# Reading two mixers' first-layer weights as plain fp32 sums and splitting them in the ring, on one Trainium2 core

## The chip, the cores and the metric

The kernel runs on one core of one Trainium2 chip. The metric is device time in microseconds (us) of one execution. The kernel before ran three times.

## What is computed

```
# attention: batch 8, 8 heads, 576 tokens, head size 64; x: [8, 576, 512]
q_s = softmax(q, axis=-1);  k_s = softmax(k, axis=tokens)
x = q_s @ (k_s^T @ v)
# first mixer (tokens, then channels, 512 -> 1536 -> 512)
u = x + (relu(x^T @ w_tok1) @ w_tok2)^T
y = u + relu(u @ w1b) @ w2b
# second mixer (512 -> 2048 -> 512)
out = y + relu(layernorm(y) * g @ w1c) @ w2c
```

## The kernel before

**Precision.** All matrices are fp32. An operand is split in two fp32r halves, `hi` (a rounded copy) and `lo` (the rest), and each product is three matmuls: hi by hi, lo weights by hi, hi weights by lo (L1131 to L1133). The channel mixers use Winograd's form of a 2 by 2 block product: seven products of sums of blocks instead of eight. The weights' sums are made once by the kernel and read many times.

**Three stages.** Phase A runs eight batches (`step(i, later)`): softmaxes, `product_kv`, the token mixer, and the store of u to HBM. Stage B is the channel mixer with w1b and w2b, stage C the one with w1c and w2c; each runs over five groups of tokens (462 or 456 columns twice), so there are ten positions `pos`, 0 to 4 in B and 5 to 9 in C.

**Calls and entries.** A position of B has three calls with w1 (`c.j` = 0, 1, 2) of seven products (p = 0 to 6) and one call with w2 of seven products of three entries each: 42 entries. A position of C has four calls with w1 and one with w2 with four entries per product: 56 entries. An entry is one 512 KB piece of split weight sums, 12 matmuls. Entry n lies in slot n % 4 of `w_ring`; its load (`load_entry`, L359, issued by SP in order with all other loads and stores) waits until entry n - 4 has been used. Product p waits for the eviction of product p - 2 (`take`: ScalarE for p = 0, 1, 2, 6 at L650, VectorE for p = 3, 4, 5 at L950). ScalarE also applies `relu` (L656) to products 4 and 5 after VectorE's take.

**Units.** The weight sums are prepared in 28 units (12 for B: 6 of w1b, 6 of w2b; 16 for C). For a unit GpSimd issues two loads (`load_unit`, L416 and L417), makes four sums (`sum_unit`, L423 to L428), ScalarE makes hi (`hi_unit`, L550), GpSimd (in phase A) or VectorE (later, L841, in two parts) makes lo, and GpSimd issues the 1,792 KB store to `ws_dram` (`store_unit`, L447). Units 0 to 7 are prepared in and right after phase A; the others at fixed entries of B, listed in `HI_AT` (unit 8 at entry 2, then 5, 8, 12, 27, 36, then five per position). Position 0's w2 entries 21, 22 and 23 may load only when the units below 8, below 10 and below 12 are stored.

**The normalisation.** During the first three w1 calls of positions 4 to 8, `norm` prepares the next position's input for stage C in steps bound to products: at j = 1, p = 4 ScalarE makes `s_hi` (L687), at p = 5 VectorE makes `s_lo` (L1043), and after p = 6 TensorE runs the four matmuls of `moment` (L1280, L1281) on them.

**The values.** `load_v` (L289) loads a batch's v in five DMAs of 512-byte runs into a tile whose rows hold 128 values and a one (129 columns). `product_kv` waits for all five.

## Time and profile before

| | us |
|---|---|
| median of three runs | 1572.3 |
| lowest and highest | 1562.66, 1573.31 |
| profiled execution | 1563.69 |
| its span | 1561.9 |

The profiled execution's time is 1.8 us over its span, and it stands 8.6 us under the median of the runs. In the profile TensorE is busy in 94% of the span, VectorE in 69%, ScalarE in 45%, GpSimd in 20%; matmul ends are modelled, so the distance between starts says more than busy time. PE is TensorE, DVE VectorE, ACT ScalarE, POOL GpSimd, SP the queue that issues most DMAs.

### The profile page before, as it was taken

The page shows a single profiled execution, that of the slowest core. Times are in us where ns is not written, and L with a number is a line of the kernel's source. Part 1 is how long each engine was busy: PE and PEld are TensorE (multiplying, and loading weights), DVE is VectorE, ACT ScalarE, POOL GpSimd, SP SyncE. Part 2 cuts the span into 40 slices and gives each one's busy share as a digit, 9 for nine tenths or more (in the row PEclk, how much of TensorE's full clock was granted, in tenths as well). Part 3 has the DMA queues.
Part 4 walks back from the last instruction along what each step waited for, and adds up shares of the span by engine and source line. Part 5 has one row for each costly group of instructions (what it writes and reads, how often), then busy time and mean ns, then how long its engine had stood idle before and what let it go on. Part 6 is the DMA issues. An engine that isn't in the chain of part 4 may idle for free.

```text
span 1561.9 us, 19837 instructions
## 1 busy us (share of the span) xinstructions
PE 1472.2 (94%) x7584; PEld 1322.4 (85%) x7584; DVE 1076.6 (69%) x1165; ACT 698.2 (45%) x844; POOL 309.0 (20%) x315
## 2 busy tenths in 40 slices
PE   6999896898999999899989999999999999999998
PEld 5988885787888887788878888888888888889998
DVE  7987876397486486496696687568657856872276
ACT  5656654352453453352452453344345424532342
POOL 6587785323303312300000000000000000000000
PEclk9999998899999999999999999999999999999999
DMA  7899985989989989979658767766876687667766
GB/s 241 256 306 296 299 282 202 403 318 366 354 291 379 372 294 362 352 288 317 240 184 300 248 209 266 249 247 219 275 243 228 237 277 244 211 219 256 251 214 199
DMA packets 150334, 429.28 MB, mean 275 GB/s; under 512 B 14240, under 2 KB 43488, under 8 KB 150240
## 3 DMA queue, kind: packets, MB, share of 16 engines
q1 hardware_dynamic: 132768, 361.94, 67.6%
q0 software_dynamic: 17472, 66.07, 11.8%
q8 instruction: 61, 1.00, 0.3%
q14 instruction: 33, 0.27, 0.1%
HBM read 348.26 MB, written 79.69 MB: 274 GB/s over the span
## 4 chain that ended last, share of the span: by engine, by line
PE 74%; DMA 10%; DVE 7%; issue 3%; SPq 2%; POOL 2%; ACT 2%; DVEq 0%; ACTq 0%; POOLq 0%
PE ps L1131 24%; PE ps L1133 23%; PE ps L1132 23%; DMA w_ring<-w_scratch_B 6%; DMA vt<-v 2%; SPq L289 2%; DMA qt<-q 1%; DVE o_lo L980 1%; DVE x_lo L834 1%; PE ps L1155 1%; DMA w_op<-w2b 1%; PE ps L1166 1%; DVE q_sum L761 1%; POOL q_lo L464 0%; DVE h L950 0%
## 5 line engine op out<-in xcount | busy, mean ns | idle before, releaser
L1131 PE MATMUL ps<-x_hi,w_ring 128*128 128x462 f32 (+1 forms) x980 | 369.2, 377 | 44.1 <-issue 15.1
L1131 PE MATMUL ps<-o_hi,w_ring 128*128 128x462 f32 (+1 forms) x980 | 367.4, 375 | 9.6 <-DVE o_lo L980 7.9
L1133 PE MATMUL ps<-x_hi,w_ring 128*128 128x462 f32 (+1 forms) x980 | 366.7, 374 | 0.0
L1132 PE MATMUL ps<-x_lo,w_ring 128*128 128x462 f32 (+1 forms) x980 | 366.7, 374 | 0.0
L1132 PE MATMUL ps<-o_lo,w_ring 128*128 128x462 f32 (+1 forms) x980 | 364.8, 372 | 0.0
L1133 PE MATMUL ps<-o_hi,w_ring 128*128 128x462 f32 (+1 forms) x980 | 364.6, 372 | 0.0
L671 ACT CAST o_hi<-h 128x924 fp32r<-128x924 f32 (+1 forms) x210 | 202.3, 963 | 254.8 <-PE ps L1133 225.0
L980 DVE TENSOR_TENSOR o_lo<-h,o_hi 128x924 fp32r<-128x924 f32 (+1 forms) x210 | 240.8, 1150 | 61.2 <-ACT o_hi L671 61.2
L1131 PEld LDWEIGHTS ps<-x_hi,w_ring 128*128 128x128 f32 x980 | 186.2, 190 | 74.3 <-issue 31.2
L1131 PEld LDWEIGHTS ps<-o_hi,w_ring 128*128 128x128 f32 x980 | 185.1, 189 | 40.1 <-issue 17.5
L950 DVE TENSOR_TENSOR h<-ps,h 128x924 f32<-128x924 f32 (+1 forms) x90 | 100.6, 1117 | 163.5 <-PE ps L1133 163.1
L1132 PEld LDWEIGHTS ps<-x_lo,w_ring 128*128 128x128 f32 x980 | 186.8, 191 | 20.6
L1133 PEld LDWEIGHTS ps<-x_hi,w_ring 128*128 128x128 f32 x980 | 186.0, 190 | 20.6
L1133 PEld LDWEIGHTS ps<-o_hi,w_ring 128*128 128x128 f32 x980 | 185.0, 189 | 20.6
L1132 PEld LDWEIGHTS ps<-o_lo,w_ring 128*128 128x128 f32 x980 | 185.1, 189 | 20.0
L650 ACT ACTIVATE h<-ps 128x924 f32<-128x924 f32 (+1 forms) x120 | 112.8, 940 | 194.9 <-PE ps L1133 194.9
L656 ACT ACTIVATE h<-h 128x924 f32<-128x924 f32 (+1 forms) x60 | 58.5, 976 | 188.3 <-DVE h L950 188.3
L992 DVE TENSOR_TENSOR res<-ps,res 128x924 f32<-128x924 f32 (+1 forms) x70 | 78.1, 1115 | 54.1 <-PE ps L1133 54.1
L834 DVE TENSOR_TENSOR x_lo<-xn,x_hi 128x924 fp32r<-128x924 f32 (+1 forms) x70 | 80.9, 1166 | 32.3 <-ACT x_hi L566 32.1
L566 ACT CAST x_hi<-xn 128x924 fp32r<-128x924 f32 (+1 forms) x70 | 66.3, 957 | 17.5 <-DVE xn L820 8.1
L671 ACT CAST o_hi<-last_pair 128x924 fp32r<-128x924 f32 (+1 forms) x35 | 33.8, 965 | 45.3 <-PE ps L1133 45.3
L980 DVE TENSOR_TENSOR o_lo<-last_pair,o_hi 128x924 fp32r<-128x924 f32 (+1 forms) x35 | 39.2, 1119 | 15.5 <-ACT o_hi L671 15.5
(140 smaller groups left out, 1831.3 us busy)
## 6 DMA issues: line engine op xcount, KB each, us to landing
w_ring<-w_scratch_C SPq DMA_DIRECT2D x280, 512.0 KB, 3.8
w_ring<-w_scratch_B SPq DMA_DIRECT2D x210, 512.0 KB, 5.6
w_scratch_C<-w_out POOLq DMA_DIRECT2D x8, 1792.0 KB, 11.7
w_scratch_C<-last_pair POOLq DMA_DIRECT2D x8, 1792.0 KB, 11.8
w_scratch_B<-w_out POOLq DMA_DIRECT2D x6, 1792.0 KB, 10.4
w_scratch_B<-last_pair POOLq DMA_DIRECT2D x6, 1792.0 KB, 9.9
kt<-kT SPq DMA_DIRECT2D x32, 288.0 KB, 6.0
u_scratch<-u_out SPq DMA_DIRECT2D x32, 288.0 KB, 3.8
```

The costliest lines, as they stand in the source:

```text
L289: sp.dma_start(vt[0:rows, t, :, 0:P], v[b, t * P:t * P + rows, :].rearrange("p (c e) -> p c e", c=NC))\
L566: nc.scalar.copy(x_hi[:, p, :, 0:n], x).then_inc(x_hi_made, 1)
L650: nc.scalar.activation(hidden(dst, c.j, c.n), bank[:, :, 0:c.n], func)\
L656: nc.scalar.activation(x, x, ACT.Relu).then_inc(relu_made, 1)
L671: nc.scalar.copy(o_hi[:, g % RO, :, 0:c.n], hidden((0, 1, 1, 2, 0, 3, 3)[p], e, c.n)).then_inc(o_hi_made, 1)
L834: nc.vector.tensor_tensor(x_lo[:, p, :, 0:n], x, x_hi[:, p, :, 0:n], ALU.subtract)\
L950: nc.vector.tensor_tensor(x, bank[:, :, 0:c.n], x, ALU.add).then_inc(taken["dve"], 1)
L980: nc.vector.tensor_tensor(o_lo[:, g % RO, :, 0:c.n], src, o_hi[:, g % RO, :, 0:c.n], ALU.subtract)\
L992: nc.vector.tensor_tensor(y, bank[:, :, 0:c.n], y, ALU.add).then_inc(taken["dve"], 1)
L1131: mm(dst, a_hi, b_hi, start=start, stop=False, skip_group_check=onto)
L1132: mm(dst, a_hi, b_lo, start=False, stop=False, skip_group_check=onto)
L1133: return mm(dst, a_lo, b_hi, start=False, stop=stop, skip_group_check=onto)
```

## The change

1. **Plain entries.** All w1 calls but the last of a position (j = 0, 1 in B; 0, 1, 2 in C) read plain fp32 sums: 256 KB an entry, in 1,024-byte pieces on the SBUF side, put in the place of the ring slot's lo half. ScalarE makes hi in the ring (`hi_entry`), VectorE makes lo over the plain sum (`lo_entry`), both at the slot of the entry two before, ahead of that slot's take. TensorE waits for `wr_lo`.
2. **Plain units.** Units 0 to 3 and 12 to 17 are stored by GpSimd as sums (896 KB), without hi and lo.
3. **The order of units.** Six units instead of eight are finished in phase A, units 6 and 7 only summed; the hi steps are at entries 2, 4, 9, 11, 15, 17, 28, 37. GpSimd's loop loads and sums unit n + 2 around the store of unit n.
4. **Tokens.** The input splits of position 0 (`hi_x`, `lo_x`, `sum_x`) are made earlier, in the idle times of the last batch.
5. **Values.** v is rearranged on the host so that a row of v's tile (256 values around a one, 257 columns) is filled by 1,024-byte runs: one DMA of 896 KB and four small ones.

```
-    UNITS_A = NB
-    HI_AT = {e: UNITS_A + i for i, e in enumerate((2, 5, 8, 12, 27, 36))}
+    UNITS_A = NB - 2
+    HI_AT = {e: UNITS_A + i for i, e in enumerate((2, 4, 9, 11, 15, 17, 28, 37))}
...
+    for n in PLAIN:
+        if n >= RW:
+            first = [c.e0 for c in CALLS if c.e0 <= n and (c.j == 0 or c.j < 0)][-1]
+            SPLIT_AT[max(n - 2, first - 1)].append(n)
...
+                if n in TURN:
+                    sp.dma_start(w_ring[:, n % RW, :, 1, :].bitcast(fp32), wp_dram[c.stage][local])\
+                      .then_inc(w_in[n % RW], 16)
+                    return
...
-                wait(pool, wp_lo, 2 * (n - 1))
+                if n >= 2 and split_unit(n - 2):
+                    pool.wait_ge(wp_lo, 2 * splits(n - 1))
+                elif n >= 2:
+                    units_stored(pool, n - 1)
...
-            for n in range(NB, U0["C"] + UNITS["C"]):
-                sum_unit(n)
-                if n + 1 < U0["C"] + UNITS["C"]:
-                    load_unit(n + 1)
-                store_unit(n)
+            sum_unit(UNITS_A + 1)
+            for n in range(UNITS_A, U0["C"] + UNITS["C"]):
+                if n + 2 < U0["C"] + UNITS["C"]:
+                    load_unit(n + 2)
+                if split_unit(n):
+                    store_unit(n)
+                if n + 2 < U0["C"] + UNITS["C"]:
+                    sum_unit(n + 2)
+                    if not split_unit(n + 2):
+                        store_sums(n + 2)
...
+            def hi_entry(n):
+                act.wait_ge(w_in[n % RW], 16 * (n // RW + 1))
+                nc.scalar.copy(w_ring[:, n % RW, :, 0, :], w_ring[:, n % RW, :, 1, :].bitcast(fp32)).then_inc(wr_hi, 1)
...
+            def lo_entry(n):
+                x = w_ring[:, n % RW, :, :, :]
+                dve.wait_ge(wr_hi, TURN[n] + 1)
+                nc.vector.tensor_tensor(x[:, :, 1, :], x[:, :, 1, :].bitcast(fp32), x[:, :, 0, :], ALU.subtract)\
+                  .then_inc(wr_lo, 1)
...
-            hi_unit(NB - 2)
-            for p in (2, 3):
+            hi_entry(2)
+            hi_entry(3)
+            for p in (5, 6):
                 hi_x(0, p)
-            hi_unit(NB - 1)
...
                     for p in range(7):
+                        for n in SPLIT_AT[c.e0 + p]:
+                            hi_entry(n)
                         if p in (0, 1, 2, 6):
                             take(c, p)
```

## Rows read from the trace of the kernel before

**Rows 1.** The page: span, and busy time of VectorE.

```profile
span 1561.9 us, 19837 instructions
...
PE 1472.2 (94%) x7584; PEld 1322.4 (85%) x7584; DVE 1076.6 (69%) x1165; ACT 698.2 (45%) x844; POOL 309.0 (20%) x315
```

**Rows 2.** Stretches: length, busy PE, PEld, DVE, ACT, POOL, granted clock, DMA share, GB/s.

```profile
0.00:243.50 243.50, 211.78 (x1664) 206.41 (x1665) 197.55 (x358) 141.35 (x262) 172.54 (x165) 0.99 0.88 278
243.50:387.00 143.50, 114.22 (x507) 98.50 (x505) 95.34 (x81) 60.27 (x60) 57.56 (x60) 0.92 0.89 329
387.00:501.40 114.40, 108.74 (x504) 93.99 (x504) 77.31 (x70) 51.27 (x51) 33.67 (x35) 1.00 0.92 338
...
616.40:730.00 113.60, 107.74 (x504) 94.43 (x505) 72.88 (x67) 49.54 (x50) 15.67 (x20) 1.00 0.91 323
730.00:844.30 114.30, 109.25 (x514) 96.87 (x512) 84.85 (x81) 49.92 (x54) 0.00 (x0) 0.99 0.69 243
...
1131.30:1274.70 143.40, 143.03 (x682) 127.94 (x681) 100.78 (x94) 61.45 (x66) 0.00 (x0) 1.00 0.72 245
```

**Rows 3.** TensorE's waits in position 0 (243.5 to 387): us, times, longest.

```profile
PE ps L1131 <- ACT h L650: 15.0, 3, 10.2
PE ps L1131 <- issue: 11.6, 3, 7.8
```

**Rows 4.** TensorE's waits in positions 1 to 3 (387 to 730).

```profile
PE ps L1131 <- DMA w_ring<-w_scratch_B: 10.1, 12, 1.9
```

**Rows 5.** TensorE's waits in phase A (0 to 232).

```profile
PE ps L1155 <- DMA vt<-v: 9.2, 5, 2.6
```

**Rows 6.** DMA issues by line: count, KB each, median us to landing.

```profile
w_ring<-w_scratch_B SPq DMA_DIRECT2D x210, 512.0 KB, 5.6
...
w_scratch_B<-w_out POOLq DMA_DIRECT2D x6, 1792.0 KB, 10.4
...
qt<-q SPq DMA_DIRECT2D x32, 256.0 KB, 5.2
...
vt<-v SPq DMA_DIRECT2D x32, 256.0 KB, 7.9
```

**Rows 7.** GpSimd's timeline, one round of units: start, us, what, idle before.

```profile
294.99 0.75 POOL L416 DMA_DIRECT2D w_op<-w2b  x1
...
303.63 0.73 POOL L423 TENSOR_TENSOR w_op<-w_op 128x256 f32<-128x256 f32 x1 [2.47 <-DMA w_op<-w2b]
...
306.52 0.75 POOL L416 DMA_DIRECT2D w_op<-w1c  x1
```

**Rows 8.** Landing of ring loads, position 3's w1 calls (616 to 676).

```profile
DMA to landing us min/median/max: 3.9/7.0/10.5
```

**Rows 9.** Landing of ring loads, position 7's w1 calls (1131 to 1203).

```profile
DMA to landing us min/median/max: 3.1/3.3/5.5
```

**Rows 10.** VectorE by form: the nearest 512-element subtraction, count, busy, mean ns.

```profile
L804 DVE TENSOR_TENSOR qT_lo<-ps,qT_hi 128x512 fp32r<-128x512 f32 x32 | 21.2, 685 | 3.4 <-ACT qT_hi L543 3.1
```

**Rows 11.** ScalarE by form: the nearest 512-element cast.

```profile
L537 ACT CAST q_hi<-qt 128x512 fp32r<-128x512 f32 x32 | 19.6, 616 | 29.0 <-DVE qt L778 29.0
```

**Rows 12.** VectorE's timeline in position 7, second w1 call, p = 3 to 5.

```profile
1160.00 1.12 DVE L950 TENSOR_TENSOR h<-ps,h 128x924 f32<-128x924 f32 x1 [1.16 <-PE ps L1133]
...
1162.51 1.12 DVE L950 TENSOR_TENSOR h<-ps,h 128x924 f32<-128x924 f32 x1 [0.37 <-PE ps L1133]
1165.02 1.12 DVE L950 TENSOR_TENSOR h<-ps,h 128x924 f32<-128x924 f32 x1 [1.39 <-PE ps L1133]
1166.06 1.11 DVE L1043 TENSOR_TENSOR s_lo<-ln,s_hi 128x924 fp32r<-128x924 f32 x1
```

**Rows 13.** ScalarE's timeline in the same stretch.

```profile
1163.67 0.98 ACT L656 ACTIVATE h<-h 128x924 f32<-128x924 f32 x1 [5.16 <-DVE h L950]
1164.55 0.95 ACT L687 CAST s_hi<-ln 128x924 fp32r<-128x924 f32 x1
```

**Rows 14.** TensorE's timeline in the same stretch: the first matmul of `moment`.

```profile
1167.37 0.38 PE L1280 MATMUL ps<-s_hi,mean_r 128*128 128x462 f32 x1
```

More of the change, by code:

```diff
@@ L601, in step @@
                     exp_k(i + 1, ST[1:2])
+                if later == 0:
+                    hi_entry(0)
+                    hi_entry(1)
                 for m in range(ND):
@@ L885, in step @@
                     max_q(i + 1, ST[3:])
+                if later == 0:
+                    sum_x(0, 1)
+                    lo_entry(0)
+                    lo_entry(1)
                 for c in range(NC):
```

145 lines of the change are left out of this document (97 added, 48 removed).

## The prediction, made blind

> **What bounds the kernel now.** I read first the page [rows 1], then a table of stretches cut at the positions [rows 2], then TensorE's waits in the same stretches [rows 3 to 5]. TensorE is the bound, but not equally. Position 7 takes 143.4 us for 56 entries, of which the eight matmuls of its two `moment`s take 1.7 (0.21 each, [rows 14] and the next start), so an entry at full pace takes (143.4 - 1.7) / 56 = 2.53 us, and 42 entries take 106.3. Stage C has nothing to give back. Stage B has: position 0 takes 143.5 (37.2 over pace), position 1 takes 114.4 and position 3 113.6 (position 2 is like them; together some 24 over), position 4 114.3 (8 over). In positions 1 to 3 the DMA engines are busy 91 to 94% at 323 to 346 GB/s, in C 72% at 245 [rows 2], and TensorE's named wait is the ring's load, 10.1 us in 12 times [rows 4]. In position 0 it waits for ScalarE's takes (15.0 us) and for something unnamed (11.6) [rows 3]: ScalarE stood before `hi_unit`, waiting for GpSimd's sums, with the takes queued behind it. In phase A (243.5 us, TensorE busy 211.8) the one regular wait is for v, 9.2 us in five times [rows 5].
>
> **Values and phase A.** v's DMAs of 256 KB land in 7.9 us, q's of the same size but 2,048-byte runs in 5.2 [rows 6]. 1,024-byte runs lie between; I take half the difference, some 1.4 us a DMA, and the queue of five ends some 2 to 3 us earlier. That covers the longest wait of 2.6, but TensorE is busy 87% in phase A, so right behind stand the softmax chain and GpSimd's `lo_q`. Bounds: 0 (something else is next) and 10 (all of the 9.2 and a little of GpSimd's freed time). GpSimd loses the lo of four units and the DMA engines half of four stores. The token splits and `hi_entry(0)`, `(1)` of the last batch lie in gaps of ScalarE and VectorE while TensorE runs the attention products; without that cover they would cost 2 x 0.62 and 2 x 0.69 [rows 10, 11]. I take **-5.5**; stage B then starts at 238.
>
> The Trainium skill (DMA: Bandwidth & Descriptors, Specifications) puts the least transfer for line rate at 512 bytes, so by that page v's longer runs would bring nothing. The rows speak against it: same bytes, 7.9 against 5.2 us. By the page this term would be -2 instead of -5.5.
>
> **Position 0.** The two hi steps at B's start, behind which the takes stood, are gone (units 6 and 7 move to entries 2 and 4). What is late next is the chain of units on GpSimd. A round before runs from one pair of loads to the next in 11.5 us: 8.6 to the first sum, 2.9 of sums [rows 7]. In the new loop the sum of n + 2 stands right behind its own load, with nothing to do in between but the store's issue, so a round is some 11.2 us and can't be shortened by other work. From the start of B: lo of unit 6 is made after the take of entry 4, at 17; sums of 8, 9, 10, 11 end at 28.5, 39.7, 50.9, 62.1. Their hi steps stand at entries 9, 11, 15, 17 (23, 28, 38, 43 us at full pace), so ScalarE waits again, with takes and the splits of plain entries queued behind. And `store_unit(11)` stands behind load 12, its wait, its sums, its store, and load 13: 62.1 + 11.2 + 1 + 1.3 = 75.6. The store lands 8 to 10.4 us later [rows 6], then entry 23 loads in 3.3 to 5.6 [rows 6, 9]: entry 23 starts at 87 to 92 instead of 58. Remaining: 19 entries, 48.1; a cold restart (half clock after a long stop; position 0 shows a granted clock of 0.92 in [rows 2]) 2.5; ring loads slowed by the plain units that now follow without waiting for entries, 6 (as in each of positions 1 to 3). Sum 88 + 48 + 2.5 + 6 = 144.5 against 143.5: **+1**. Ends: rounds of 9 us (the loads landing in 6) give 133, rounds of 12.5 give 152.
>
> **Positions 1 to 3.** 14 of 42 entries load 256 KB instead of 512 KB, 3.7 of 22 MB; position 1 loses nearly all unit traffic (units 14 to 17 are through by then). 11.8 MB of units in position 1 fall to some 2.4. Position 1 gives back 5.4 of its 8; positions 2 and 3, where the w2 units keep their size, half of theirs, 4 and 3.6. **-13**. Ends: 0 and -20. Against it: a plain entry must land 1.3 us earlier, since hi (0.62) and lo (0.69) follow [rows 10, 11]. The ring gives an entry the time of three, 7.6 us; the landing may be 7.3 before and 6.0 after. The median in position 3's w1 calls was 7.0 [rows 8].
>
> **Position 4 and stage C.** Here the loads land in 3.3 us [rows 9], 2.7 under what a plain entry may take, so the DMA side is covered. The engines are not. Per position, 21 `lo_entry` (14 in B) add 21 x 0.69 = 14.5 us to a VectorE busy for 100.8 of 143.4 [rows 2], and most of what it has in the w1 calls is `norm`. The step that ends last is in the second call. Before: the take of p = 4 at 1162.51, relu on ScalarE to 1164.65, `s_hi` to 1165.50, then `s_lo` from 1166.06 to 1167.17, and `moment` at 1167.37, with no slack [rows 12 to 14]. After: entry 14's `hi_entry` stands at the slot of entry 12, so behind that relu and `s_hi` (ScalarE, in order), and `lo_entry` stands on VectorE ahead of the take of p = 5 and of `s_lo`. The chain is then s_hi end 1165.5, hi to 1166.1, lo to 1166.8, take to 1167.9, `s_lo` to 1169.0: 1.8 later. Two more `lo_entry` between 1160.00 and 1162.51, where VectorE had 0.37 idle, put the take of p = 4 some 0.8 later: together 2.6. In the same way the first moment is 0.35 late, and in the third call, where three dependent newton steps, a scaling and a take per slot leave no room, the takes of p = 3 and 4 are 0.75 and 0.25 late. Sum 3.9 per position for 5 to 8: **+15.5**; position 4 has no `lo_entry` in its last call and in the slot of entry 12: **+0.7**. Position 9 has no norm: 0. Ends: 1.5 a position (the s_hi chain alone, less what pipelining saves), 6; and 4.5, 18.
>
> **Sum.** -5.5 + 1 - 13 + 0.7 + 15.5 = -1.3. Against the profiled execution's 1563.7 that is 1562.4. The median of the runs stands 8.6 above it, at 1572.3, with one of three runs at 1562.7; from it the sum gives 1571, and I say 1570.
>
> **Rivals.**
> *A, the start keeps pace.* If the unit rounds take 9 us (position 0: -10), v's waits go entirely (-8), DMA waits of positions 1 to 3 go nearly (-17) and the s_hi chain costs only its lower end (+6), the sum is -8 - 10 - 17 + 0.7 + 6 = -28: 1544. With the first and the last of these alone, -5.5 - 10 - 13 + 0.7 + 6 = -22: 1550. For it: DMA share of 0.9 falls by a tenth; GpSimd leaves VectorE alone at B's start. Against it: the load of [rows 7] took 8.6 us, and nothing in the new loop shortens it.
> *B, the split makes the ring too short.* In positions 0 to 3 a plain entry's period is (landing + 0.3 + 1.3) / 3. It decides from a landing of 6.0 us. If 1,024-byte pieces keep the landing at 7.0, each of 14 entries takes 2.87 instead of 2.53, 4.8 a position, 19 in all, and the 13 are not gained: 1570 + 32 = 1602. With a landing of 6.4 it is 2.67 an entry, 8 in all, and still without the 13: 1592. For it: [rows 8]. Against it: half the bytes, and position 1 nearly empty of units.
> *C, 512-byte runs were already enough.* v's DMAs land as before, TensorE's wait of up to 2.6 us [rows 5] stays, and only GpSimd's and the DMA engines' freed time counts, -2 for phase A: 1575. Against it: 7.9 against 5.2 us [rows 6]. This is what the rule of the Trainium skill named above would do.
> *D, halving doesn't take load off.* If an engine's time per packet, not its bytes, is what fills the DMA share, the plain entry (256 pieces of 1,024 bytes instead of 128 of 4,096) keeps its cost, positions 1 to 3 gain only from the units, -6: 1578.
>
> **How the numbers follow.** This kernel's runs spread over 0.7%, so 1% (15.7 us) is about what can be told from no change. Chances: forecast 0.48, A 0.22, B 0.14, C 0.08, D 0.08. Within 1% (1556.6 to 1588): forecast, C, D, and the weak ends of A and B cancel in part: 0.62. Faster 0.23, slower 0.15. The range leaves out the far ends of A and B: 1545 to 1589.
>
> **What would show it.** In the profile after: phase A's end at 238 with no wait for v above 1 us; in position 0 a long idle of TensorE before the entry that needs unit 11, named by w_ring's load, at 75 to 90 us from the start of B, and ScalarE waiting for GpSimd's sums; position 1 under 110 us; positions 5 to 8 at 147.3 instead of 143.4 each, with an idle of 2 to 3 us before `moment` in the second call. I am wrong if positions 5 to 8 keep 143.4 (then faster by 1%), if entry 23 starts at 60 to 70 us, or if ring loads of plain entries in positions 1 to 3 land later than 6 us.

## The result, and the profile after

The changed kernel takes 1595.4 us, median of four runs (1589.3 to 1595.8), against 1567.5 for the kernel before, median of four (1562.3 to 1573.3). The ratio is 1.0176, with a 95% interval of 1.0143 to 1.0209: slower by 28 us, where 1570 was forecast. Its profiled execution took 1595.77, the span 1594.0.

The page of the changed kernel, span and busy time, beside [rows 1]:

```profile
span 1594.0 us, 20247 instructions
...
PE 1480.9 (93%) x7584; PEld 1322.9 (83%) x7584; DVE 1170.9 (73%) x1332; ACT 774.8 (49%) x1009; POOL 289.9 (18%) x303
```

VectorE has 94 us more work, ScalarE 77; TensorE has the same 7584 matmuls. What counts is where TensorE stands still. The changed kernel's stretches, cut where each position's first matmul starts (columns as in [rows 2]): phase A, positions 0 to 4, position 7.

```profile
0.00:238.90 238.90, 211.00 (x1664) 206.19 (x1665) 205.46 (x363) 137.91 (x263) 163.13 (x161) 0.99 0.83 262
238.90:390.70 151.80, 114.37 (x507) 97.38 (x505) 96.70 (x91) 62.39 (x71) 66.81 (x71) 0.91 0.86 309
390.70:502.60 111.90, 108.11 (x505) 95.92 (x505) 75.78 (x76) 51.90 (x61) 15.92 (x21) 0.98 0.73 252
502.60:626.80 124.20, 110.72 (x504) 95.02 (x505) 83.78 (x85) 58.97 (x67) 31.45 (x35) 0.97 0.83 292
626.80:742.90 116.10, 110.57 (x504) 95.55 (x505) 81.43 (x83) 56.97 (x64) 12.57 (x16) 0.98 0.78 273
742.90:858.30 115.40, 108.48 (x513) 95.35 (x512) 92.02 (x93) 56.95 (x68) 0.00 (x0) 1.00 0.64 211
1153.50:1302.70 149.20, 145.76 (x682) 128.82 (x681) 113.50 (x115) 72.62 (x87) 0.00 (x0) 0.99 0.60 199
```

The same cut for every kernel, in us, from one matmul start to the next; the names are those of the experiments below.

| kernel | A | 0 | 1 | 2 | 3 | 4 | 5 to 8, each | 9 | span |
|---|---|---|---|---|---|---|---|---|---|
| before | 243.5 | 143.5 | 114.4 | 115.0 | 113.6 | 114.3 | 143.4-143.6 | 143.8 | 1561.9 |
| after | 238.9 | 151.8 | 111.9 | 124.2 | 116.1 | 115.4 | 147.4-149.2 | 143.9 | 1594.0 |
| v_only | 238.7 | 140.8 | 116.7 | 116.8 | 113.0 | 113.4 | 143.4-143.5 | 143.8 | 1556.9 |
| v_timed | 240.1 | 144.9 | 120.5 | 114.7 | 115.0 | 113.5 | 143.4 | 143.8 | 1566.1 |
| none_plain | 240.2 | 143.1 | 124.0 | 118.1 | 113.2 | 113.3 | 143.3-143.5 | 143.9 | 1569.4 |
| c_split | 236.0 | 149.7 | 121.5 | 123.5 | 114.3 | 114.6 | 143.3-143.5 | 143.9 | 1577.1 |
| b_split | 243.0 | 148.8 | 109.4 | 114.7 | 111.4 | 114.1 | 147.6-149.2 | 143.8 | 1578.6 |
| b_unsplit | 236.9 | 148.6 | 108.0 | 121.3 | 118.4 | 113.8 | 147.4-149.2 | 143.8 | 1582.6 |
| full_load | 240.2 | 157.7 | 113.6 | 130.5 | 117.4 | 118.8 | 147.4-149.2 | 143.8 | 1615.4 |
| onepiece | 236.6 | 153.7 | 114.1 | 124.4 | 113.0 | 115.2 | 147.4-149.1 | 143.8 | 1592.5 |
| store11 | 238.0 | 144.4 | 117.0 | 123.7 | 115.4 | 115.5 | 147.3-149.3 | 143.9 | 1591.2 |
| move14 | 237.6 | 144.7 | 111.5 | 125.7 | 115.1 | 115.2 | 145.2-145.5 | 143.9 | 1575.4 |
| early | 236.8 | 139.4 | 116.3 | 125.5 | 117.0 | 115.3 | 147.4-149.2 | 143.8 | 1586.0 |
| apart | 238.4 | 156.5 | 112.2 | 119.1 | 114.0 | 115.6 | 147.5-149.2 | 143.8 | 1594.4 |
| all_fixes | 240.2 | 143.8 | 113.0 | 119.2 | 114.8 | 115.3 | 145.2-145.5 | 143.9 | 1571.8 |
| one_all | 235.9 | 140.4 | 113.4 | 116.6 | 114.2 | 115.5 | 145.2-145.5 | 143.9 | 1561.5 |
| pieces_2k | 242.2 | 145.7 | 122.3 | 124.0 | 117.2 | 114.9 | 143.4-143.9 | 143.9 | 1584.5 |
| pieces_1k | 241.3 | 149.9 | 127.7 | 127.9 | 122.3 | 115.4 | 143.3-143.5 | 144.3 | 1602.3 |
| best1 | 241.7 | 138.1 | 111.3 | 119.6 | 111.8 | 114.2 | 143.4-143.5 | 143.8 | 1554.3 |
| one_b | 236.5 | 136.4 | 112.1 | 114.8 | 116.1 | 115.2 | 143.3-143.6 | 143.9 | 1548.8 |

From before to after: A -4.6, position 0 +8.3, positions 1 to 3 -2.5, +9.2 and +2.5 (together +9.2), position 4 +1.1, positions 5 to 8 together +18.0, position 9 +0.1; sum +32.1. Each row is one profiled execution. Phase A scatters by some 4 us where its code is the same (240.2 in all_fixes, 236.0 in c_split), and position 0 by more (151.8 and 144.7 before anything that move14 edits), so differences of that size in these two columns are not told as causes. Positions 1 to 3 scatter too, above all position 1, which takes over what position 0 leaves. v_only and v_timed are one kernel; the three positions together take 346.5 us in one and 350.2 in the other. The changed kernel, move14, store11 and early have the same code there and take 352.2, 352.3, 356.1 and 358.8. A difference of less than some 7 us in that sum is therefore not told as a cause. Position 2 alone repeats better: 124.2, 125.7, 123.7 and 125.5.

TensorE's waits in position 0 of the changed kernel (238.9 to 390.7), beside [rows 3]:

```profile
PE ps L1225 <- DMA w_ring<-w_scratch_B: 16.8, 1, 16.8
PE ps L1225 <- ACT h L725: 8.2, 2, 5.8
PE ps L1225 <- DVE o_lo L1070: 4.2, 1, 4.2
```

One stop of 16.8 us is new. Of the two kinds in [rows 3], the takes are down from 15.0 us to 8.2 and the unnamed one is down from 11.6 to 3.0. GpSimd's timeline shows what it waits for (columns as in [rows 7], which shows the same round before):

```profile
304.44 0.75 POOL L468 DMA_DIRECT2D w_op<-w1c  x1
...
312.43 1.56 POOL L475 TENSOR_TENSOR w_op<-w_op 128x256 f32<-128x256 f32 x1 [5.55 <-DMA w_op<-w1c]
313.95 1.60 POOL L476 TENSOR_TENSOR w_op<-w_op 128x256 f32<-128x256 f32 x1
...
320.32 0.75 POOL L468 DMA_DIRECT2D w_op<-w1c  x1
321.07 0.73 POOL L469 DMA_DIRECT2D w_op<-w1c  x1
321.80 0.97 POOL L506 DMA_DIRECT2D w_scratch_B<-last_pair  x1
```

The last line is the store of unit 11, 83 us after position 0's start; unit 11 had been ready since 312.4, when VectorE's second lo of it ended. The store stands behind unit 12's sums, which take 1.5 to 1.6 us each here (0.73 in [rows 7]), and unit 13's loads. Entry 23's load goes out at 331.1, and TensorE starts on the entry at 337.1.

ScalarE's wait in position 2 (502.6 to 626.8), its end in ScalarE's timeline, TensorE's first matmul of position 3, and the ring's landing in position 2's w1 calls and in its w2 call:

```profile
ACT w_ring L618 <- DMA w_ring<-w_sums_B: 18.0, 5, 11.5
```

```profile
625.38 2.00 ACT L618 CAST w_ring<-w_ring 128x512 fp32r<-128x512 f32 x3 [11.51 <-DMA w_ring<-w_sums_B]
```

```profile
626.82 0.72 PE L1225 MATMUL ps<-x_hi,w_ring 128*128 128x462 f32 x1 [5.35 <-issue]
```

```profile
DMA to landing us min/median/max: 3.0/5.0/10.5
DMA to landing us min/median/max: 3.2/6.0/12.5
```

The median of 5.0 is well under the 7.0 of [rows 8], in position 3, but the longest is 10.5, and 12.5 in the w2 call at whose end the next position's plain entries load. Three entries stood in ScalarE's queue behind one landing, and were cast in one stretch when it came; TensorE stood still for 5.35 us up to 626.8.

Position 7, second w1 call: VectorE, then ScalarE, then TensorE, beside [rows 12 to 14].

```profile
1189.92 0.69 DVE L925 TENSOR_TENSOR w_ring<-w_ring 128x512 fp32r<-128x512 f32 x1 [2.41 <-ACT w_ring L618]
1190.53 1.11 DVE L1040 TENSOR_TENSOR h<-ps,h 128x924 f32<-128x924 f32 x1
1191.56 1.11 DVE L1133 TENSOR_TENSOR s_lo<-ln,s_hi 128x924 fp32r<-128x924 f32 x1
```

```profile
1187.54 0.98 ACT L731 ACTIVATE h<-h 128x924 f32<-128x924 f32 x1 [2.39 <-DVE h L1040]
1188.42 0.95 ACT L762 CAST s_hi<-ln 128x924 fp32r<-128x924 f32 x1
1189.27 0.61 ACT L618 CAST w_ring<-w_ring 128x512 fp32r<-128x512 f32 x1
```

```profile
1192.72 0.48 PE L1374 MATMUL ps<-s_hi,mean_r 128*128 128x462 f32 x1 [2.35 <-DVE s_lo L1133]
```

That is the foretold chain: `s_hi`, the entry's hi, its lo, the take, `s_lo`, and then `moment`, 2.35 us late.

By form, the split's two operations (columns as in [rows 10]):

```profile
L925 DVE TENSOR_TENSOR w_ring<-w_ring 128x512 fp32r<-128x512 f32 x175 | 123.9, 710 | 188.9 <-ACT w_ring L618 188.1
L618 ACT CAST w_ring<-w_ring 128x512 fp32r<-128x512 f32 x175 | 107.3, 614 | 110.2 <-DMA w_ring<-w_sums_B 57.9
```

DMA issues of the changed kernel, beside [rows 6]:

```profile
w_ring<-w_scratch_B SPq DMA_DIRECT2D x140, 512.0 KB, 3.9
w_ring<-w_sums_B SPq DMA_DIRECT2D x70, 256.0 KB, 3.4
```

### The profile page after: what moved, and what is told of

Same layout as the page of the kernel before. It is cut to its first block, busy times and chain, and to the rows that moved or that the text cites. A ratio compares the mean times of both kernels' runs of the same rounds, so it can differ in the third digit from the quotient of the medians.

```text
span 1594.0 us, 20247 instructions
## 1 busy us (share of the span) xinstructions
PE 1480.9 (93%) x7584; PEld 1322.9 (83%) x7584; DVE 1170.9 (73%) x1332; ACT 774.8 (49%) x1009; POOL 289.9 (18%) x303
## 4 chain that ended last, share of the span: by engine, by line
PE 64%; DVE 12%; DMA 10%; ACT 6%; issue 5%; POOL 3%; SPq 1%; DVEq 0%; ACTq 0%; POOLq 0%
PE ps L1225 21%; PE ps L1227 20%; PE ps L1226 20%; DMA w_ring<-w_scratch_B 4%; DVE h L1040 2%; DMA qt<-q 2%; DVE x_lo L911 2%; DMA w_ring<-w_sums_B 1%; ACT h L725 1%; DVE q_sum L838 1%; ACT ln L758 1%; DVE w_ring L925 1%; ACT w_ring L618 1%; POOL q_lo L523 1%; DVE qt L855 1%
## 5 line engine op out<-in xcount | busy, mean ns | idle before, releaser
L1070 DVE TENSOR_TENSOR o_lo<-h,o_hi 128x924 fp32r<-128x924 f32 (+1 forms) x210 | 236.3, 1127 | 67.2 <-ACT o_hi L746 67.1
L925 DVE TENSOR_TENSOR w_ring<-w_ring 128x512 fp32r<-128x512 f32 x175 | 123.9, 710 | 188.9 <-ACT w_ring L618 188.1
L1226 PEld LDWEIGHTS ps<-x_lo,w_ring 128*128 128x128 f32 x980 | 187.2, 191 | 20.5
L618 ACT CAST w_ring<-w_ring 128x512 fp32r<-128x512 f32 x175 | 107.3, 614 | 110.2 <-DMA w_ring<-w_sums_B 57.9
```

The lines of the kernel that those rows point to most:

```text
L618: nc.scalar.copy(w_ring[:, n % RW, :, 0, :], w_ring[:, n % RW, :, 1, :].bitcast(fp32)).then_inc(wr_hi, 1)
L925: nc.vector.tensor_tensor(x[:, :, 1, :], x[:, :, 1, :].bitcast(fp32), x[:, :, 0, :], ALU.subtract)\
L1070: nc.vector.tensor_tensor(o_lo[:, g % RO, :, 0:c.n], src, o_hi[:, g % RO, :, 0:c.n], ALU.subtract)\
L1226: mm(dst, a_hi, b_lo, start=False, stop=False, skip_group_check=onto)
```

## The experiments

Times with one number come from one run; the kernel before took 1555.9 beside v_only, store11, move14 and b_split, 1569.1 beside none_plain, c_split, early and apart, 1567.0 beside b_unsplit and all_fixes, 1565.5 (median of eight) beside pieces_1k, onepiece, one_all and one_b, and 1571.0 beside full_load and pieces_2k. The readings below go by the stretches of the table.

**v_only and v_timed: the values alone.** The kernel before with part 5 of the change and nothing else.

```
-        vt = sb("vt", [P, NT, NC, P + 1], fp32, a)
+        vt = sb("vt", [P, NT, NC // 2, 2 * P + 1], fp32, a)
```

> The kernel before with the changed value loads alone (1,024-byte runs, five DMAs a batch). The changed kernel ended phase A 4.6 us earlier (238.9 instead of 243.5). Theory: the values' earlier landing is most of it, TensorE's wait for v falls from 9.2 us to under 2.5, and phase A ends at 240 to 241; everything after it is as before (143.4 to 144 us for position 0, 143.4 for positions 5 to 8). Rival (512-byte runs were enough, GpSimd's freed time did it): the wait stays at 8 to 9 us and phase A ends at 243 to 244.

> The kernel before with the changed value loads alone, timed. In the first look phase A ended 4.8 us earlier than in the profile of before and the rest was as before within the scatter of position 0. Theory: 4 to 7 us faster than before, ratio 0.996 to 0.998. Rival (what phase A gives is taken back by position 0, where units 6 and 7 set the start): ratio 0.999 to 1.001.

v_only's phase A is 238.7 us, v_timed's (the same kernel) 240.1, the changed kernel's 238.9. TensorE's waits for v in v_only (0 to 232), beside [rows 5]:

```profile
PE ps L1164 <- DMA vt<-v: 4.4, 6, 1.4
```

Timed against the kernel before, 12 runs gave a median of 1564.1 (1558.9 to 1567.9) against 1566.0, a ratio of 0.9979 (0.9959 to 1.0000): a gain of 2.0 us that the interval does not quite set apart from none. The waits did not fall under 2.5 us, as expected, but to 4.4, and 4.9 in v_timed.

The other traces show a second cause of phase A's gain. v's large DMA, in v_only and in the changed kernel (0 to 232):

```profile
vt<-v SPq DMA_DIRECT2D x8, 896.0 KB, 10.6
```

```profile
vt<-v SPq DMA_DIRECT2D x8, 896.0 KB, 6.9
```

| v | units of stage B | kernels | large DMA lands in | TensorE waits for v | phase A |
|---|---|---|---|---|---|
| as before | split | before, pieces_1k, pieces_2k | | 7.8-9.2 | 241.3-243.5 |
| new runs | split | v_only, v_timed, none_plain, b_split, best1 | 10.5-10.8 | 4.4-7.7 | 238.7-243.0 |
| new runs | plain | the other twelve | 6.6-7.3 | 1.1-3.4 | 235.9-240.2 |

The values alone take part of the waits away. The plain units of stage B take away as much again. It is not the bytes of their stores: full_load, one of the twelve, stores these units' sums twice, as many bytes as before, and reads 7.3 and 1.1. What remains is that hi and lo of four units are no longer made in phase A, and that their stores go out earlier for it (the first at 72 us instead of 85); the two were not separated.

**store11: the store of unit 11 ahead of unit 12's sums.**

```
-                if split_unit(n):
+                if split_unit(n) and n != 11:
                     store_unit(n)
+                if n == 10:
+                    store_unit(11)
```

> The changed kernel with one store moved: GpSimd issues unit 11's store before the sums of unit 12 instead of after them and after the loads of unit 13. Theory (the 16.8 us wait of TensorE in position 0 is that store, standing 9.4 us behind on GpSimd): the store is issued at 311 to 313 instead of 321.8, the wait falls to 6 to 9 us, position 0 from 151.8 to 141 to 144 us. Rival (the DMA engines are the limit there, whatever the order): the store lands later by as much, position 0 stays at 149 to 152. All else as in the changed kernel.

The store goes out at 315.3, 77.3 after the start instead of 83, and the wait shrinks from 16.8 (238 to 382 in store11's trace):

```profile
PE ps L1227 <- DMA w_ring<-w_scratch_B: 7.3, 4, 4.1
```

Position 0 takes 144.4, but position 1 takes 117.0 instead of 111.9, and the run 1593.0. A stop of 8.0 us behind VectorE's `o_lo` has appeared beside it. move14, whose position 0 has the changed kernel's order, reads 144.7 as well. The wait follows the store; the position's length does not show it beyond its scatter. As a gain of time the run is inconclusive.

**move14: entry 14's split placed elsewhere in stage C.** Its hi is made one slot earlier on ScalarE, ahead of `relu`; its lo on VectorE after the take and `s_lo`.

```
+    EARLY = [c.e0 + 14 for c in CALLS if c.stage == "C" and c.j == 0 and c.pos < NX - 1]
...
-                        for n in SPLIT_AT[c.e0 + p]:
-                            hi_entry(n)
+                        for n in SPLIT_AT[c.e0 + p] + SPLIT_AT[c.e0 + p + 1]:
+                            if (n in EARLY) == (n - 2 > c.e0 + p):
+                                hi_entry(n)
```

> The changed kernel with the split of one entry per position of stage C moved (entry 14, the first of the third call): ScalarE makes its hi ahead of the relu of p = 4 instead of behind relu and s_hi, VectorE its lo behind the take of p = 5 and s_lo instead of ahead of them. Theory (the wait for s_lo before the second moment, 2.4 us, is the chain relu, s_hi, hi, lo, take, s_lo): the wait falls to 0.5 or less and each of positions 5 to 8 from 147.5 to 145.5 or less, 8 to 10 us in all. Rival (VectorE simply has too much work in these calls, in any order): the wait moves to the next step, and the positions stay within 0.5 us of 147.5.

```profile
1177.80 0.48 PE L1380 MATMUL ps<-s_hi,mean_r 128*128 128x462 f32 x1 [0.21 <-DVE s_lo L1135]
```

The 2.35 us in front of `moment` is 0.21, and positions 5 to 8 take 145.2 to 145.5, 10.1 us less together. The order on two engines, not the work, made that part.

**b_split, c_split and none_plain: plain entries in one stage or in none.** The rest of the change stays.

```
-        return stage in "BC" and 0 <= j < G1S[stage] - 1
+        return stage == "C" and 0 <= j < G1S[stage] - 1     # b_split
+        return stage == "B" and 0 <= j < G1S[stage] - 1     # c_split
+        return stage == "none" and 0 <= j < G1S[stage] - 1  # none_plain
```

> The changed kernel with plain entries and plain units in stage C alone; stage B's w1 entries are read split, 512 KB, as before. The order of units stays the changed one. Positions 2 and 3 took 115.0 and 113.6 us before and 124.2 and 116.1 in the changed kernel. Theory 1 (the split in the ring makes a late landing dearer): positions 2 and 3 return to 114 to 117 and 113 to 115. Theory 2 (GpSimd now issues a unit's load and store together, in one clump of 2.25 MB, and this alone delays the ring): they stay at 122 to 126 and 116 to 118 or are longer, since the entries are larger. Positions 5 to 8 stay at 147.5. Phase A ends 1 to 3 us later than 238.9.

> The changed kernel with plain entries and units in stage B alone. Theory: positions 5 to 8 return to 143.4 each (16 to 18 us less than in the changed kernel), as nothing else binds there; positions 1 to 3 get the full unit traffic back, in clumps, on a ring that needs its loads 1.3 us earlier, so they are slower than in the changed kernel: 116 to 120, 122 to 128, 115 to 120. Rival (stage C is slow for some other reason, such as 1,024-byte stores of w2 or the order of units): positions 5 to 8 stay above 145.

> The changed kernel with every entry and unit split as before: what is left of the change is the values' runs, the earlier token splits and the new order of units. Compared with the kernel that has the values' runs alone (phase A 238.7, position 0 140.8, positions 1 to 3 116.7, 116.8, 113.0) it shows what the new order does. Theory (the new order is what makes position 0 slow, through unit 11's late store, and costs little later): position 0 at 148 to 155, positions 1 to 3 at 112 to 117, positions 5 to 8 at 143.4. Rival (the slow position 0 comes from the plain entries or units): position 0 at 138 to 143.

b_split took 1580.4, c_split 1579.1, none_plain 1571.2. c_split and none_plain put positions 5 to 8 back to 143.4: the 18 us of stage C come from its plain entries alone. For stage B, b_split's stretches of positions 1 to 3, without plain entries there:

```profile
391.80:501.20 109.40, 106.54 (x504) 94.44 (x504) 65.67 (x62) 44.85 (x47) 15.92 (x22) 1.00 0.80 288
501.20:615.90 114.70, 108.01 (x504) 94.08 (x505) 75.19 (x70) 51.27 (x51) 28.62 (x35) 1.00 0.92 341
615.90:727.30 111.40, 108.06 (x504) 94.10 (x505) 70.75 (x67) 49.65 (x50) 12.97 (x16) 1.00 0.92 334
```

Together 335.5 us, with a DMA share of 0.92 in two of them, against 352.2 at 0.73 to 0.83 in the changed kernel. The less busy DMA engines go with the slower positions. none_plain's stretches:

```profile
383.30:507.30 124.00, 112.56 (x505) 95.45 (x504) 76.34 (x71) 51.29 (x51) 34.79 (x39) 0.97 0.90 333
507.30:625.40 118.10, 108.78 (x505) 93.89 (x505) 75.85 (x70) 51.15 (x51) 31.14 (x35) 1.00 0.91 335
625.40:738.60 113.20, 109.48 (x505) 95.44 (x506) 70.83 (x67) 49.50 (x50) 12.21 (x16) 0.98 0.89 322
```

none_plain missed its expectation: position 0 took 143.1 instead of 148 to 155, position 1 took 124.0 instead of 112 to 117, and position 2 was 1 us over that range. c_split's position 1 was 1.5 over its range, its position 3 0.7 under. Four kernels that share the new order of units show what each half of the plain entries and units does, positions 1 to 3 together:

| | stage B split | stage B plain |
|---|---|---|
| stage C's units split | 355.3 (none_plain) | 359.3 (c_split) |
| stage C's units plain | 335.5 (b_split) | 352.2 (after) |

Plain units of stage C, less traffic for the same ring, give 19.8 us where stage B is split, most of it in position 1 (124.0 to 109.4), and 7.1 where it is plain. Plain entries and units of stage B give nothing in either row: they cost 4.0, within the scatter, or 16.7. And none_plain itself takes 12.3 us more than the kernel before (343.0), or 5.1 more than v_timed (350.2): the new order of units costs something there, how much is not separated from the scatter.

**early: the hi steps of units 6 to 11 at entries 0, 2, 8, 12, 16 and 19, with store11's edit.**

```
-    HI_AT = {e: UNITS_A + i for i, e in enumerate((2, 4, 9, 11, 15, 17, 28, 37))}
+    HI_AT = {e: UNITS_A + i for i, e in enumerate((0, 2, 8, 12, 16, 19, 28, 37))}
```

> The changed kernel with the hi steps of units 6 and 7 at entries 0 and 2 instead of 2 and 4, those of 8 to 11 at 8, 12, 16, 19 instead of 9, 11, 15, 17 (near where their sums come), and unit 11's store ahead of unit 12's sums. Theory (position 0 is a chain of rounds on GpSimd that starts at the lo of unit 6, and each hi step placed ahead of its sums stops ScalarE's takes): the chain starts 5 us earlier, unit 11 is stored at 70 us from B's start instead of 80 to 83, TensorE's waits for ScalarE's takes shrink from 8 to under 4 us, and position 0 takes 134 to 140. Rival (the DMA engines fill the time): it stays at 144 to 152.

Position 0 took 139.4, the lowest of the changed kernel's line so far, and TensorE's wait for ScalarE's takes 3.3 instead of 8.2; position 1 took 116.3 instead of 111.9, so about a third was given back. The longest wait for the ring is still 12.7 us, against store11's 4.1, in a shorter position 0: its length does not follow that one wait. The run took 1587.8.

**apart: from unit 18 on, the load of unit n + 2 waits until the store of unit n has landed.**

```
+                if n >= 18:
+                    store_unit(n)
+                    units_stored(pool, n + 1)
                 if n + 2 < U0["C"] + UNITS["C"]:
                     load_unit(n + 2)
-                if split_unit(n):
+                if split_unit(n) and n < 18:
                     store_unit(n)
```

> The changed kernel with GpSimd's load of unit n + 2 held back until unit n's store has landed, for units 18 and up (positions 1 to 3), so that the 0.5 MB and the 1.75 MB don't come as one clump. Theory (late landings from clumps meet a ring that bears only 6.0 us): the longest ring landing in positions 2 and 3 falls from 12.5 and 11.2 us to under 10, position 2 from 124 to 117 to 120, position 3 from 116 to 113 to 115. Rival (any unit store is enough to make a plain entry late): positions 2 and 3 stay within 1.5 us of 124.2 and 116.1.

Landing in position 2's w2 call (567 to 626 in apart's trace), beside the 12.5 above:

```profile
DMA to landing us min/median/max: 3.2/4.6/8.7
```

The longest landing fell by 3.8 us and position 2 from 124.2 to 119.1, with the same bytes; all_fixes, below, has the same edit and reads 119.2. Position 3 went from 116.1 to 114.0, not clear of its scatter (115.1 to 117.0 where the code is the same). A unit's store (1,792 KB) and the next unit's loads, issued together, are one cause of the late landings. The run took 1596.2 because its position 0 took 156.5, which the edit does not touch.

**b_unsplit: small loads, no split.** This kernel leaves out the split of stage B's plain entries: TensorE reads the plain sum for both factors.

```
-    TURN = {n: i for i, n in enumerate(PLAIN)}
+    TURN = {n: i for i, n in enumerate([n for n in PLAIN if n >= C0])}
...
-                            w = [w_ring[:, n % RW, kk, s, i * P:(i + 1) * P] for s in range(2)]
+                            w = [w_ring[:, n % RW, kk, s, i * P:(i + 1) * P]
+                                 for s in ((1, 1) if n in PLAIN and n not in TURN else (0, 1))]
```

> The changed kernel, but the fp32 sums that stage B's calls read in the ring (entries of sequence A's calls in the first mixer, one 256 KB load each, as in the changed kernel) are not split: TensorE waits for their landing alone and reads the same sum as both factors. The kernel leaves out the split of these entries into high and low parts, and ScalarE's and VectorE's two operations for each; loads, stores, unit order and the token moves stay. Theory (late landings are dear because the split stands in ScalarE's and VectorE's queues behind the landing, and holds everything behind it): position 2 falls from 124.2 us by 8 us or more, to 110-116, position 3 from 116.1 to 108-113, position 1 at 107-111. Rival (the clumps of loads and stores alone slow these positions, whoever waits for the landing): position 2 stays at 122 or more and position 3 at 115 or more. Position 0 scatters by several us in the same code and tells nothing here. Positions 5 to 8 as in the changed kernel, 147.5-149, since stage C's split stays.

108.0, 121.3 and 118.4: together 347.7, only 4.5 under the changed kernel; position 2 at 121.3 lies between the two expectations and position 3 at 118.4 on the rival's side. The theory that the split alone makes late landings dear fell here: without any split, small loads still take 12.2 us more than b_split's large ones. TensorE's stop before position 3 is there as well:

```profile
614.84 0.72 PE L1234 MATMUL ps<-x_hi,w_ring 128*128 128x462 f32 x1 [4.31 <-issue]
```

It is 4.01 us in none_plain, with no plain entries at all, and 1.3 in the kernel before and in b_split.

**full_load: the fourth corner, large loads and the split.** A plain entry of stage B is loaded as 512 KB in pieces of 4,096 bytes, half of it a copy that nobody reads.

```
+                if n in TURN and c.stage == "B":
+                    sp.dma_start(w_ring[:, n % RW, :, :, :].rearrange("p k s f -> p k (s f)").bitcast(fp32),
+                                 wp_dram["B"][local]).then_inc(w_in[n % RW], 16)
+                    return
```

> The changed kernel, but in stage B a plain entry is loaded as 512 KB in 128 pieces of 4,096 bytes, of which one half is a copy that nobody reads (the units store the sums twice); hi and lo are still made in the ring. With the version with no plain entries in B (335.5 us in positions 1 to 3), the one with small loads and no split (347.7) and the changed kernel (small loads and split, 352.2) this is the fourth corner: large loads and split. Theory S (the small loads themselves land late beside units and stores): positions 1 to 3 together at 336-343 us, position 2 at 118 or less, and no stop of over 3 us before position 3's first entry. Rival T (a late landing of either size is enough once the split stands behind it, and the two causes cover each other): 347 or more, position 2 at 122 or more.

The stretches of its positions 1 to 3:

```profile
397.90:511.50 113.60, 107.07 (x504) 94.61 (x505) 75.61 (x76) 52.35 (x61) 14.79 (x20) 1.00 0.80 278
511.50:642.00 130.50, 114.24 (x505) 97.68 (x505) 83.95 (x84) 59.09 (x66) 30.50 (x35) 0.96 0.87 307
642.00:759.40 117.40, 110.38 (x505) 95.20 (x506) 81.24 (x82) 57.52 (x65) 13.48 (x16) 0.99 0.87 305
```

361.5 together, and the run took 1617.2: past the rival's 347. The four corners, positions 1 to 3 together:

| | read as loaded | split in the ring |
|---|---|---|
| 512 KB loads | 335.5 (b_split) | 361.5 (full_load) |
| 256 KB loads | 347.7 (b_unsplit) | 352.2 (after) |

With loads of 512 KB the split costs 26.0 us, of which 9.1 is busy time of TensorE, at a granted clock down to 0.96 instead of 1.00. With loads of 256 KB it costs 4.5, within the scatter. Halving the loads gives 9.3 with the split in place and costs 12.2 without it. So the two don't add, and neither can be told as a cost of its own. The 9.3 is little over the scatter. Whether piece length explains it is taken up by the next two.

**pieces_1k and pieces_2k: piece size alone, in the kernel before.** The ring's rows are padded by 16 bytes, so that each 512 KB load lands in 512 pieces of 1,024 bytes, or 256 of 2,048, instead of 128 of 4,096.

```
-        w_ring = sb("w_ring", [P, RW, 2, 2, 2 * P], f32r)
+        w_ring = sb("w_ring", [P, RW, 2, 2, 2 * P + 4], f32r)      # 1k
+        w_ring_all = sb("w_ring", [P, RW, 2, 4 * P + 4], f32r)     # 2k
```

> The kernel before with one thing changed: each 512 KB ring load lands in 512 pieces of 1,024 bytes instead of 128 of 4,096 (a ring whose rows are padded by 16 bytes); the same bytes, nothing else. Theory P (between queues, what a transfer gets goes by pieces and not by bytes, so small pieces make a ring load land late whenever units or stores are under way): the ring's median landing in position 3's w1 calls rises from 7.0 us to 9 or more, and positions 1 to 3 from 114.4, 115.0 and 113.6 to 122 or more each. Rival Q (only bytes count): positions 1 to 3 within 2 us of the kernel before, the landing 6.5 to 7.5.

> The kernel before with each 512 KB ring load in 256 pieces of 2,048 bytes instead of 128 of 4,096 (1,024-byte pieces gave 127.7, 127.9 and 122.3 us in positions 1 to 3, 34.9 over the kernel before). If an engine's time per piece is a fixed part and a part by bytes, the excess goes by the number of pieces added, 128 against 384: a third, 11.6 us, positions 1 to 3 together at 352-358. If only pieces under 2,048 bytes cost, they stay at 341-346.

pieces_1k's positions 1 to 3, with the same bytes as [rows 2]:

```profile
391.20:518.90 127.70, 113.60 (x505) 98.39 (x506) 80.50 (x70) 51.12 (x51) 30.88 (x35) 0.95 0.94 318
518.90:646.80 127.90, 112.42 (x506) 96.87 (x505) 78.03 (x70) 51.13 (x51) 30.33 (x35) 0.97 0.94 308
646.80:769.10 122.30, 112.90 (x505) 98.44 (x504) 74.43 (x68) 49.54 (x50) 15.74 (x20) 0.94 0.89 291
```

343.0 us before, 363.5 with 2,048-byte pieces, 377.9 with 1,024: 20.5 and 34.9 more, and the runs took 1586.3 and 1604.1. Neither guess on how it grows held: the first 128 pieces added cost more than a third of what 384 cost. The median landing in position 3's w1 calls did not rise to 9 either; it stands at 7.0 as in [rows 8], and the longest rose from 10.5 to 12.6. What the pages show is the queue's own time (pieces, MB, share of 16 engines' span), before and with 1,024-byte pieces:

```profile
q1 hardware_dynamic: 132768, 361.94, 67.6%
```

```profile
q1 hardware_dynamic: 320928, 361.94, 70.8%
```

Share times 16 times the span is 16,893 engine-us before (0.676 x 16 x 1561.9) and 18,151 after: 1,258 for 188,152 more pieces, 6.7 ns a piece at equal bytes. The same figure differs by 324 engine-us between v_only and v_timed, one kernel, so this is an estimate good to some 2 ns. A position of B has 42 x 384 = 16,128 more pieces, 108 engine-us, 6.8 us of 16 engines at full share, of 11.6 measured. The rest is not explained.

**onepiece: piece size in the changed kernel.** Plain entries lie in their slot as all hi, then all sums: 128 pieces of 2,048 bytes instead of 256 of 1,024.

```
-                    sp.dma_start(w_ring[:, n % RW, :, 1, :].bitcast(fp32), wp_dram[c.stage][local])\
+                    sp.dma_start(w_ring[:, n % RW, 1, :, :].bitcast(fp32), wp_dram[c.stage][local])\
```

> The changed kernel with one thing changed: a plain entry lies in its slot as all hi and then all sums, so that its 256 KB land in 128 pieces of 2,048 bytes instead of 256 of 1,024. Bytes, splits, units and their order stay. Theory P (pieces): the plain loads that followed the clump at position 2's end and landed in 9.8 us land in 7 or less; position 1 at 108-111, position 2 at 115-120 instead of 124.2, position 3 at 110-114 instead of 116.1. Rival Q (only bytes and the clumps of loads and stores count): positions 1 to 3 within 2 us of 111.9, 124.2 and 116.1. Positions 5 to 8 stay at 147.5-149 by both.

Positions 1 to 3 took 114.1, 124.4 and 113.0, together 351.5 against 352.2, and the run 1594.3: no change. So small pieces are dear where all 512 KB come in them, and halving their number in the 256 KB loads brings nothing here. Why small loads without the split cost time thus stays open.

**all_fixes and one_all: the repairs together.** The edits of early, store11, apart and move14; one_all has onepiece's layout as well.

> The changed kernel with all of its plain entries, with the four repairs together: the hi steps of units 6 to 11 at entries 0, 2, 8, 12, 16 and 19, the store of unit 11 ahead of the sums of unit 12, the load of unit n + 2 held back until the store of unit n has landed for n from 18 on, and the early place of entry 14's split in stage C. Theory (each repair acts on its own positions, so they add): position 0 at 139 us (as with the early steps), position 1 at 112-116, position 2 at 119 and position 3 at 114 (as with loads held back), positions 5 to 8 at 145.5 (as with the moved split); the span 1562-1570 us. Rival (the repairs only shift the same lateness, and what is won in position 0 is given back in positions 1 to 3): position 1 at 118 or more, and the span over 1575.

> The version with the four repairs together (hi steps at 0, 2, 8, 12, 16, 19; store of unit 11 first; loads held back from unit 18 on; entry 14's split moved) and the plain entries in 128 pieces of 2,048 bytes. Theory P: 5 to 10 us less than the four repairs alone (span 1571.8), 1562-1567, out of positions 1 to 3 (113.0, 119.2, 114.8 there). Rival Q: 1570-1573.

all_fixes took 1573.6 with a span of 1571.8, 1.8 over its expectation, by position 0 at 143.8 instead of 139; the other positions came as foretold, so the repairs add. one_all took 1563.3, span 1561.5. Of the 10.3 us between them 7.7 lie in phase A and position 0, whose scatter is of that size, and only 2.8 in positions 1 to 3, so this is no evidence for theory P.

**best1 and one_b: versions that beat both kernels.** best1 has no plain entries, the values' new runs, the new order of units with early's hi steps, the store of unit 11 first, and loads held back from unit 12 on. one_b is the same with plain entries in stage B, in 2,048-byte pieces.

```
-                if n >= 18:
+                if n >= 12:
                     store_unit(n)
                     units_stored(pool, n + 1)
```

> The version that the runs point to: the values' runs, the earlier token splits, all entries and units split as before, the hi steps of units 6 to 11 at entries 0, 2, 8, 12, 16, 19, unit 11's store ahead of unit 12's sums, and from unit 12 on the next load held back until the store has landed. Theory (each of the changed kernel's losses has its own cause and each is taken away): phase A 239, position 0 at 134 to 140, positions 1 to 3 at 114 to 118, 114 to 117, 112 to 115, positions 5 to 8 at 143.4; span 1548 to 1556, 0.3 to 1% faster than before. Rival (positions 1 to 3 are at the DMA engines' limit, and what position 0 gains they lose): span 1557 to 1566, no faster than the values alone.

> Plain entries in stage B alone, in 128 pieces of 2,048 bytes (stage C's calls read split sums as in the kernel before), with hi steps at 0, 2, 8, 12, 16, 19, the store of unit 11 first and loads held back from unit 12 on. Theory P: phase A 238, position 0 139, positions 1 to 3 110, 115 and 112, position 4 114, stage C as before (4 x 143.4 + 143.8): a span of about 1546, and 1.0 to 1.5% under the kernel before, less than the same version with no plain entries at all (span 1554.3). Rival Q: positions 1 to 3 at 112, 120 and 114, a span of 1555 or more.

best1: 1557.4, median of 12 runs (1547.7 to 1570.5), against 1566.0 before, ratio 0.9950 (0.9921 to 0.9979). one_b: 1554.3, median of five (1548.1 to 1557.0), against 1565.5, ratio 0.9918 (0.9884 to 0.9952). Both are faster than the kernel before, by under 1%, and one_b's interval overlaps best1's. one_b fell short of the 1.0 to 1.5% expected, with position 3 at 116.1 instead of 112; best1's position 2 took 119.6 instead of 114 to 117. Positions 1 to 3 take 342.7 in best1 and 343.0 in one_b: plain entries in B, in the best arrangement found, neither cost nor gave anything there.

## Why the prediction was wrong

**The step that failed is the one on positions 1 to 3, -13 foretold and +9.2 measured.** It said that half-size entries take load off the DMA engines, that these positions are short of DMA, and that the split's 1.3 us is covered as long as a landing takes 6.0. The load did come off: the share fell from [rows 2]'s 0.92 and 0.91 to 0.73 and 0.78 in positions 1 and 3, and the median landing in position 3's w1 calls from 7.0 to 4.2. Yet the plain entries of stage B, which were to give part of the 13, cost 16.7 us (b_split to the changed kernel), and in two other surroundings 4.0 and 0.3 (none_plain to c_split, best1 to one_b). They gave nothing anywhere. The +9.2 is made up like this: the new order of units with the values' runs takes the three positions from 343.0 to 355.3, the plain units of stage C take them to 335.5, the plain entries and units of stage B to 352.2. The gain from less unit traffic was there, then: 19.8 us, or 7.1 where stage B is plain. The cost of the new order in these positions stood in the sum at nothing, and the cost of B's plain entries was taken to be covered.

Why the cover failed is shown in part. It was judged by the median, and that stayed under 6.0; what TensorE met were the longest landings, 10.5 and 12.5 in position 2, behind which hi, lo and the takes of other products stand in ScalarE's and VectorE's order. apart shortened them and position 2 with them. But the split is not all of it. Without it, b_unsplit's small loads already cost 12.2 of the 16.7, and the stop before position 3 is 4.31 us there against 5.35. Why small loads cost time without a split stays open. A second trace of each of the four corners was not taken.

Rival B, at a chance of 0.14, had this direction. Its condition, plain entries landing in 6.4 to 7.0 us, did not come true at the median, so it is luck that its 1592 is near the 1595.8 of the profiled execution.

**Position 0, +1 foretold and +8.3 measured.** The mechanism held: the long stop before entry 23 behind unit 11's store, and takes held up behind hi steps. The chain of rounds was mis-sized. Unit 11's sums ended 65.6 us after B's start instead of 62.1, and GpSimd's sums of unit 12 took 1.5 to 1.6 us each and not 0.73, 3.3 more: the store went out at 83 instead of 75.6, and entry 23 started 98 us after B's start, not 87 to 92. Part of the 8.3 is scatter (144.7 in move14).

**Phase A, -5.5 foretold, -4.6 measured, in part for another reason.** The prediction laid it to the values first. They alone gave 2.0 us in 12 timed runs, and took TensorE's waits for v from 9.2 us [rows 5] to 4.4. Only with the plain units of stage B do the waits fall to the changed kernel's 1.8:

```profile
PE ps L1249 <- DMA vt<-v: 1.8, 2, 1.2
```

That freed time stood in the sum without a number of its own; that the total came near is luck in part. Rival C, v's waits as before, is wrong on the waits and right that the freed time counts.

The rule of the Trainium skill (DMA: Bandwidth & Descriptors, Specifications) that 512 bytes suffice for line rate would have given -2. For the values the runs do not decide it. In the ring it does not hold: pieces of 1,024 bytes instead of 4,096 cost 34.9 us in three positions.

**Stage C, +15.5 foretold, +18.0 measured; position 4, +0.7 and +1.1.** The chain was right to the instruction: 2.35 us before `moment` where 2.6 were worked out, and move14 took it away. Of the 2.0 us that stay after move14, some 0.44 is the first moment. Some positions, position 7 among them, take 1.5 us more because TensorE's clock fell after the stop: its mean granted clock is 0.99 there, and 1.00 in those at 147.4 to 147.7. 1190 to 1200 of the changed kernel, granted clock 0.83:

```profile
1190.00:1200.00 10.00, 7.65 (x29) 6.45 (x28) 6.70 (x8) 4.28 (x6) 0.00 (x0) 0.83 0.15 49
```

**Rival D, that halving takes no load off, falls as stated**: in position 7 the rate went from 245 to 199 GB/s and the share from 0.72 to 0.60. Its premise, a cost per piece beside the bytes, shows in pieces_1k all the same, at an estimated 7 ns.

**The sum.** Four terms of five had the right sign and were within 3 us, or 7 for position 0. The fifth, positions 1 to 3, was out by 22 of the 33 us between -1.3 and +32.1, and its bounds, 0 and -20, left out that it could cost time. The range ended at 1589, under the 1592 and 1602 worked out for rival B.

## What to carry to other kernels

When a consumer moves from "wait for the landing" to "wait, then two operations on two in-order engines", look at the longest landings beside the largest store that can be under way, and not only at the median: here the median stayed under the allowed 6.0 us and the positions grew longer. Each step that is put in an engine's order is placed against the chain that ends last there: one slot to the side was worth 10.1 us here, with the same work. A part of a change has no price of its own where other parts use the same queue: the same plain entries cost 16.7, 4.0 and 0.3 us. Before a difference between two traces is told, take two traces of one kernel: the three positions differed by 3.7 us between v_only and v_timed.

## What the runs showed of the hardware

- At equal bytes, ring loads in 1,024-byte pieces made positions 1 to 3 34.9 us longer, in 2,048-byte pieces 20.5, with the DMA share at 0.89 to 0.94. In stage C, at a share of 0.72 before and 0.77 with 1,024-byte pieces, they cost nothing in positions 5 to 8 (143.3 to 143.9).
- Half-size loads had lower median landings, but the longest did not get shorter: 7.5 and 9.7 us before in position 2's w1 calls, 5.0 and 10.5 after, at a lower DMA share. Over all of position 2 the longest is 10.4 before, 12.5 after, 12.3 in full_load and 11.4 in none_plain, both with 512 KB loads, and 10.2 in b_split: it goes more with the order and size of the units than with the load's own size.
- v's 896 KB DMA landed in 10.5 to 10.8 us where hi and lo of all of stage B's units in phase A were made there, and in 6.6 to 7.3 where four of them were left as sums, in full_load too, which stores as many bytes.
- GpSimd's sums of 128x256 took 1.5 to 1.6 us at 312 to 319 and 0.73 in [rows 7]. VectorE was at work beside the slow ones. In the traces before and after, the 65 sums beside which VectorE did nothing took at most 0.75; all 40 that took over 1.2 had a VectorE instruction beside them, though many others with one took 0.73 as well.
